# Gate words made during routing and laid side by side by ScalarE, the iota moved into the attention stage, tile counts summed onto the ranks by TensorE

### Which function is being tuned?

```python
# attention over 4 batches, 8 heads, 768 steps, head dim 48, gives x: 3072 tokens x 384
def _moe_ref(x, w_skip, w_gate, w1, w2):      # layer 1; layer 2 is the same without the skip and without "xc +"
    do_compute = x @ w_skip > 0
    xc = x[do_compute]
    logits = xc @ w_gate                      # 8 experts
    e_idx = np.argmax(logits, axis=1)
    probs = np.exp(logits - logits.max(-1, keepdims=True))
    probs /= probs.sum(-1, keepdims=True) + 1e-09
    gate_w = probs[np.arange(len(xc)), e_idx]
    for e in range(8):
        h = np.maximum(xc[e_idx == e] @ w1[e], 0.0)      # 384 -> 1024
        y[e_idx == e] = gate_w[e_idx == e, None] * (h @ w2[e])
    out[do_compute] = xc + y
```

### What does the change do?

- `gate_words` used to be one product on VectorE in `moe`, behind the table, in the order (tile, piece, column). Now VectorE makes it in `route`, while TensorE places the token numbers, in the order (piece, column, tile), and ScalarE copies it into the old order in two halves. TensorE does all 24 gate matmuls ahead of its first transpose of gathered rows; before, that transpose stood between the two halves.
- The big iota (128 x 3072 int16) on GpSimd moves from `route` of layer 1 to the end of the attention stage.
- `ps_rank` is laid out by expert, and a TensorE matmul of `ident` with `seen` adds the tile counts; TensorE waits for `seen` before its 48 warming transposes. On VectorE one `scalar_tensor_tensor` reads the sum; the subtraction for `base`, the multiplication for `first_place` and one addition on `pos` are gone (`base` is now the scan's output with a leading zero).
- The first two `w_lo` pieces of layer 1 move from `route` to `moe` on VectorE.

```diff
 # attention, gpsimd, after its last step
+            pool.wait_ge(row_done, STEPS)
+            pool.iota(iota[:], [[1, P], [0, STEPS]], base=0, channel_multiplier=0, allow_small_or_imprecise_dtypes=True)
 # route
+        words_by_column = sb("gate_words_by_column", [P, 3, NCOL, TILES], BF16)
-        ps_rank = ps_places[:, 0:TILES * E].rearrange("p (i e) -> p i e", e=E)
+        ps_rank = ps_places[:, 0:TILES * E].rearrange("p (e i) -> p e i", e=E)
 # route, gpsimd
+            pool.memset(n_tiles[:, 0:1], 0.0).then_inc(made, 1)
-                pool.iota(iota[:], [[1, P], [0, TILES]], base=0, channel_multiplier=0, **exact).then_inc(iota_made, 1)
 # route, tensor
-            pe.matmul(ps_rank, neg_lower[:], chosen[:], start=True, stop=True).then_inc(ranked, 1)
+            pe.matmul(ps_rank, neg_lower[:], chosen[:].rearrange("p i e -> p e i"), start=True, stop=False).then_inc(ranked, 1)
+            pe.wait_ge(seen_made, 1)
+            pe.matmul(ps_rank, ident[:], seen[:], start=False, stop=True).then_inc(ranked, 1)
             stay_warm(pe, ident, ps_spare[:], 6)
 # route, scalar, at its end
+            for n, half in enumerate(HALVES):
+                act.wait_ge(gates_spread, n + 1)
+                act.copy(gate_words[:, half, :, :].rearrange("p i w c -> p i (w c)"), words_by_column[:, :, :, half].rearrange("p w c i -> p i (w c)")).then_inc(gates_aside, 1)
 # route, vector
-            link(dve.tensor_reduce(n_tiles[:], over[:], AX.X, ALU.add))
-            link(dve.tensor_tensor_scan(tiles_incl[:], keep[:, 0, 1:1 + E], n_tiles[:], 0.0, ALU.mult, ALU.add))
-            link(dve.tensor_tensor(base[:], tiles_incl[:], n_tiles[:], ALU.subtract))
-            link(dve.tensor_scalar(first_place[:], base[:], float(P), None, ALU.mult))
-            link(dve.tensor_tensor(pos[:], ps_rank, seen[:].rearrange("p e i -> p i e"), ALU.add))
-            link(dve.tensor_tensor(pos[:], pos[:], first_place[:].unsqueeze(1).to_broadcast([P, TILES, E]), ALU.add))
+            link(dve.tensor_reduce(n_tiles[:, 1:1 + E], over[:], AX.X, ALU.add))
+            link(dve.tensor_tensor_scan(bases[:], keep[:, 0, 1:2 + E], n_tiles[:], 0.0, ALU.mult, ALU.add))
+            dve.wait_ge(ranked, 2)
+            link(dve.scalar_tensor_tensor(pos[:], base.unsqueeze(1).to_broadcast([P, TILES, E]), float(P), ps_rank.rearrange("p e i -> p i e"), ALU.mult, ALU.add))
             link(dve.tensor_tensor(pos[:], pos[:], chosen[:], ALU.mult))
...
-            if m == 0:
-                for n in range(2):
-                    W.lo(dve, 0, 0, n)
+            dve.wait_ge(gates_split, 5)
+            for half in HALVES:
+                wide = [P, 3, NCOL, half.stop - half.start]
+                dve.tensor_tensor(words_by_column[:, :, :, half], col_is[:, :, half].unsqueeze(1).to_broadcast(wide), pieces[:, :, half].unsqueeze(2).to_broadcast(wide), ALU.mult).then_inc(gates_spread, 1)
             dve.wait_ge(starts_made, 5 if m == 0 else 4)
             dve.wait_ge(placed, 1)
 # moe, tensor
             for n, some in enumerate(HALVES):
-                pe.wait_ge(gates_spread, n + 1)
+                pe.wait_ge(gates_aside, n + 1)
                 for i in range(some.start, some.stop):
                     ins = pe.matmul(ps_gates, row_hot[:, :, i], gate_words[:, i, :, :], start=(i == 0), stop=(i == TILES - 1))
-                if n == 0:
-                    turn_x(0, 0)
             ins.then_inc(gates_placed, 1)
+            turn_x(0, 0)
 # moe, vector, at its start
-            dve.wait_ge(gates_split, 5)
-            for some in HALVES:
-                wide = [P, some.stop - some.start, 3, NCOL]
-                dve.tensor_tensor(gate_words[:, some, :, :], col_is[:, :, some].rearrange("p c i -> p i c").unsqueeze(2).to_broadcast(wide), pieces[:, :, some].rearrange("p w i -> p i w").unsqueeze(3).to_broadcast(wide), ALU.mult).then_inc(gates_spread, 1)
             dve.wait_ge(routed, 1)
...
             if m == 0:
-                for n in range(2, W.N1):
+                for n in range(W.N1):
                     W.lo(dve, 0, 0, n)
```

More of the change, by code:

```diff
@@ L22, in stay_warm, with attention @@
             pe.transpose(spare, ident[:], ident[:])
-def attention(nc, r, k, v, w, u, W, x_rows, ident, w_g, lg, y_row, stored, load_gates, gates_loaded):
+def attention(nc, r, k, v, w, u, W, x_rows, ident, w_g, lg, y_row, stored, load_gates, gates_loaded, iota):
     B, H, S, D = r.shape
@@ L520, in route @@
             over_short = sb("over_short", [P, E, MOST])
[L521 to L524, removed]
+        n_tiles = sb("n_tiles", [P, 1 + E])
+        bases = sb("bases", [P, E + 1])
+        base, total = bases[:, 0:E], bases[:, E:E + 1]
         pos = sb("pos", [P, TILES, E])
@@ L534, in route @@
         made = sem("consts_made"); e_made = sem("e_iota_made")
-        st = sem("dve_step")
+        st = sem("dve_step"); seen_made = sem("seen_made")
         z_ready = sem("z_ready"); exp_done = sem("exp_done"); ch_ready = sem("chosen_ready"); ranked = sem("ranked")
-        limits_made = sem("limits_made"); words_made = sem("words_made"); iota_made = sem("iota_made"); own_words = sem("own_words"); tile_words = sem("tile_words"); rows_ready = sem("rows_ready"); col_equal = sem("col_equal"); placed = sem("placed"); gate_ready = sem("gate_ready"); gates_split = sem("gates_split"); starts_made = sem("starts_made"); routed = sem("routed"); last_added = sem("last_unit_added")
+        limits_made = sem("limits_made"); words_made = sem("words_made"); own_words = sem("own_words"); tile_words = sem("tile_words"); rows_ready = sem("rows_ready"); col_equal = sem("col_equal"); placed = sem("placed"); gate_ready = sem("gate_ready"); gates_split = sem("gates_split"); starts_made = sem("starts_made"); routed = sem("routed"); gates_spread = sem("gates_spread"); gates_aside = sem("gates_aside"); last_added = sem("last_unit_added")
         @block.sync
@@ L553, in _ @@
             pool.memset(keep[:], 1.0).then_inc(made, 1)
-            pool.wait_ge(made, 3)
+            pool.memset(n_tiles[:, 0:1], 0.0).then_inc(made, 1)
+            pool.wait_ge(made, 4)
             pool.affine_select(neg_lower[:], neg_lower[:], [[-1, P]], ALU.is_ge, 0.0, base=-1, channel_multiplier=1).then_inc(made, 1)
@@ L582, in _ @@
                 pool.memset(table[:, NCOL:table.shape[1], :], NOWHERE).then_inc(made, 1)
-                pool.wait_ge(made, 6 + len(fresh_rows))
+                pool.wait_ge(made, 7 + len(fresh_rows))
             if m == 0:
@@ L611, in _ @@
             pe.wait_ge(ch_ready, 1)
-            pe.wait_ge(made, 5)
+            pe.wait_ge(made, 6)
             pe.matmul(ps_tot, ones[:], chosen[:].rearrange("p i e -> p e i"), start=True, stop=True)
-            pe.matmul(ps_rank, neg_lower[:], chosen[:], start=True, stop=True).then_inc(ranked, 1)
+            pe.matmul(ps_rank, neg_lower[:], chosen[:].rearrange("p i e -> p e i"), start=True, stop=False).then_inc(ranked, 1)
+            pe.wait_ge(seen_made, 1)
+            pe.matmul(ps_rank, ident[:], seen[:], start=False, stop=True).then_inc(ranked, 1)
             stay_warm(pe, ident, ps_spare[:], 6)
@@ L669, in _ @@
             dve.wait_ge(ranked, 1)
-            link(dve.tensor_tensor_scan(seen[:].rearrange("p e i -> p (e i)"), keep[:].rearrange("p e i -> p (e i)"),
-                                        ps_places[:, TILES * E:2 * TILES * E], 0.0, ALU.mult, ALU.add))
+            dve.tensor_tensor_scan(seen[:].rearrange("p e i -> p (e i)"), keep[:].rearrange("p e i -> p (e i)"),
+                                   ps_places[:, TILES * E:2 * TILES * E], 0.0, ALU.mult, ALU.add).then_inc(seen_made, 1)
+            dve.wait_ge(seen_made, 1)
             count = seen[:, :, TILES - 1:TILES].to_broadcast([P, E, LIMITS])
-            dve.wait_ge(made, 5)
+            dve.wait_ge(made, 6)
             dve.wait_ge(limits_made, 3 if m == 0 else 6)
             link(dve.tensor_tensor(over[:], count, limit[:].unsqueeze(1).to_broadcast([P, E, LIMITS]), ALU.is_gt))
-            link(dve.tensor_reduce(n_tiles[:], over[:], AX.X, ALU.add))
-            link(dve.tensor_tensor_scan(tiles_incl[:], keep[:, 0, 1:1 + E], n_tiles[:], 0.0, ALU.mult, ALU.add))
-            link(dve.tensor_tensor(base[:], tiles_incl[:], n_tiles[:], ALU.subtract))
-            link(dve.tensor_scalar(first_place[:], base[:], float(P), None, ALU.mult))
-            link(dve.tensor_tensor(pos[:], ps_rank, seen[:].rearrange("p e i -> p i e"), ALU.add))
-            link(dve.tensor_tensor(pos[:], pos[:], first_place[:].unsqueeze(1).to_broadcast([P, TILES, E]), ALU.add))
+            link(dve.tensor_reduce(n_tiles[:, 1:1 + E], over[:], AX.X, ALU.add))
+            link(dve.tensor_tensor_scan(bases[:], keep[:, 0, 1:2 + E], n_tiles[:], 0.0, ALU.mult, ALU.add))
+            dve.wait_ge(ranked, 2)
+            link(dve.scalar_tensor_tensor(pos[:], base.unsqueeze(1).to_broadcast([P, TILES, E]), float(P), ps_rank.rearrange("p e i -> p i e"), ALU.mult, ALU.add))
```

(28 more changed lines are left out.)

### What does the profiler show before the change?

One profiled execution on the slowest core, in us unless ns is written; L12 is line 12 of the kernel. 1 busy time (PEld: TensorE's weight loads), 2 busy tenths in 40 slices (PEclk: granted clock), 3 DMA queues, 4 the chain that ended last, 5 costly groups with the idle time before them and its releaser, 6 DMA issues. The chain is left out here.

```text
span 568.0 us, 15979 instructions
## 1 busy us (share of the span) xinstructions
PE 532.8 (94%) x5507; PEld 504.1 (89%) x5508; DVE 387.9 (68%) x831; ACT 256.0 (45%) x714; POOL 261.5 (46%) x372
## 2 busy tenths in 40 slices
PE   4899999997699999999998799999999999999994
PEld 4789998986599999999986689999999999999993
DVE  5788888876988878888855837464746564637331
ACT  1233333333367656777742036362736352626230
POOL 5987778755444554444413452322433413324241
PEclk9999999997599999999998889999999999999998
DMA  9888999967087875674569514544444444111101
GB/s 153 144 168 169 166 166 167 168 216 282 25 263 248 258 241 194 224 258 131 137 220 325 155 55 145 171 143 156 163 162 158 163 144 149 47 48 42 41 2 41
DMA packets 114129, 89.59 MB, mean 158 GB/s; under 512 B 80672, under 2 KB 104931, under 8 KB 114080
## 3 DMA queue, kind: packets, MB, share of 16 engines
q1 hardware_dynamic: 105744, 73.96, 45.8%
q0 software_dynamic: 7776, 14.82, 9.4%
q10 hardware_dynamic: 560, 0.20, 0.2%
HBM read 80.44 MB, written 13.27 MB: 165 GB/s over the span
## 5 line engine op out<-in xcount | busy, mean ns | idle before, releaser
L774 DVE TENSOR_TENSOR w_lo<-w_raw,w_hi 128x384 fp32r<-128x384 f32 (+1 forms) x224 | 129.9, 606 | 3.7 <-ACT w_hi L769 3.6
L769 ACT CAST w_hi<-w_raw 128x384 fp32r<-128x384 f32 (+1 forms) x224 | 120.1, 566 | 4.3 <-issue 4.3
L1132 PE MATMUL e_ps_h<-e_x_hi,w_hi 128*128 128x192 f32 (+3 forms) x384 | 119.4, 311 | 1.0 <-ACT e_h_lo L1287 0.5
L1133 PE MATMUL e_ps_h<-e_x_lo,w_hi 128*128 128x192 f32 (+3 forms) x384 | 119.3, 311 | 0.0
L1134 PE MATMUL e_ps_h<-e_x_hi,w_lo 128*128 128x192 f32 (+3 forms) x384 | 119.2, 310 | 0.0
L1386 DVE SCALAR_TENSOR_TENSOR e_h_lo<-e_ps_h,e_h_hi 128x128 fp32r<-128x128 f32 (+1 forms) x192 | 70.2, 395 | 43.5 <-ACT e_h_hi L1288 35.7
L1132 PE MATMUL e_ps_y<-w_hi,e_h_hi 128*128 128x384 f32 x272 | 95.6, 352 | 0.0
L1134 PE MATMUL e_ps_y<-w_hi,e_h_lo 128*128 128x384 f32 x272 | 91.4, 336 | 0.0
L1133 PE MATMUL e_ps_y<-w_lo,e_h_hi 128*128 128x384 f32 x272 | 91.4, 336 | 0.0
L1132 PEld LDWEIGHTS e_ps_h<-e_x_hi,w_hi 128*128 128x128 f32 x384 | 72.7, 189 | 2.9 <-issue 0.9
L1134 PEld LDWEIGHTS e_ps_h<-e_x_hi,w_lo 128*128 128x128 f32 x384 | 72.7, 189 | 0.9
(11 more groups left out here) (207 smaller groups left out, 934.1 us busy)
## 6 DMA issues: line engine op xcount, KB each, us to landing
w_raw<-in_moe_w_dram SPq DMA_DIRECT2D x32, 1536.0 KB, 7.2
r_in<-in_r_dram SPq DMA_DIRECT2D x24, 192.0 KB, 3.2
k_in<-in_k_dram SPq DMA_DIRECT2D x24, 192.0 KB, 3.9
v_in<-in_v_dram SPq DMA_DIRECT2D x24, 192.0 KB, 4.0
x_rows<-rows SPq DMA_DIRECT2D x24, 192.0 KB, 3.4
w_raw<-x_rows SPq DMA_DIRECT2D x4, 768.0 KB, 7.1
e_late_x<-x_rows SPq DMA_DIRECT2D x2, 768.0 KB, 6.3
x_in<-x_rows,e_ent_in POOLq DMA_INDIRECT x33, 3.1
```

What stands on the lines that cost most here:

```text
L769: act.copy(self._of(self.hi1[par], self.hi2[par], n), self._of(self.raw1[par], self.raw2[par], n)).then_inc(self.hi_done[par], 1)
L774: eng.tensor_tensor(self._of(self.lo1[par], self.lo2[par], n), self._of(self.raw1[par], self.raw2[par], n), self._of(self.hi1[par], self.h ...
L1132: pe.matmul(o, s_hi, m_hi, start=(k == 0), stop=False)
L1133: pe.matmul(o, s_hi, m_lo, start=False, stop=False)
```

### How fast was the old version?

| | before |
|---|---|
| median of 3 runs | 571.41 us |
| the profiled execution: time, span | 569.74 us, 568.0 us |
| busy: TensorE, VectorE, ScalarE, GpSimd | 532.8, 387.9, 256.0, 261.5 us |
| mean granted TensorE clock, share of full speed | 0.966 |
| route 1: first instruction, table written, first expert product | 132.3, 147.6, 157.88 us |
| route 2: first instruction, table written, first expert product | 307.1, 321.3, 334.67 us |
| VectorE on the base, layer 1: L679, L680, L682 | 0.17, 0.17, 0.36 us |
| TensorE granted clock in 144 to 156 us, and in 158 to 168 us | 0.50, 1.00 |

### What happened to the run time?

The edit saved 0.82% of the run time.

| | before | after |
|---|---|---|
| median (before and after side by side, 6 runs each) | 571.33 us | 567.22 us (564.48 to 567.81) |
| ratio after / before | | 0.9918, 95% interval 0.9897 to 0.9940 |
| the profiled execution's span | 568.0 us | 564.9 us |
| mean granted TensorE clock, share of full speed | 0.966 | 0.971 |
| layer 1: route's start to table written, to first expert product | 15.35, 25.60 us | 16.55, 24.27 us |

The change is faster by 4.1 us. The spans of the two profiles, one execution of each kernel, differ by 3.1 us, and the marks share this out: route 1 starts 1.39 us later (attention, discussed with the third experiment), its start to the first product takes 1.33 us less, layer 1's products up to route 2 0.55 less, route 2's start to its first product 2.62 less, and the rest is equal within 0.01.

A forecast was written before the change was run, and what follows sets the result against it. TensorE sets the end and waits at both layers' starts for the table, then the gathered rows. Layer 1 -3.2 and layer 2 -3.1 make -6.3; 0.5 kept for moved stalls leaves -5.8: 565.6 us, range 563.6 to 569.3.

The forecast's parts named there:

- Gathers held up by VectorE's products: Behind the table: gate-word products slow descriptor making; without them the last needed gather starts about 3 us (layer 1), 4 (layer 2) earlier.
- Table of layer 1 at its old time within 0.3 us, of layer 2 about 0.5 us later: In the routes: warming transposes, 6.17 us long, start later behind `seen`; layer 1 saves the iota's time, layer 2 has none.
- The iota costs about 1.5 us of VectorE's time in layer 1: Route 1: VectorE's small operation under the iota took 1.86 us, layer 2's like one 0.18; about 1.5 us come off.
- ScalarE's copies, about 1.5 us each, end before TensorE is free: ScalarE's copies of the gate words: about 1.5 us each, ending before TensorE is free.
- The 24 gate matmuls, now wholly ahead of the first transpose, take 0.5 us back in layer 2: TensorE, before the first transpose: the gate matmuls (2.7 us) take some 0.5 us back in layer 2, none in layer 1.
- Sum: Both layers' starts: layer 1 -3.2, layer 2 -4.1 + 0.5 + 0.5 = -3.1, together -6.3 us.
- The 0.5 us held back for stalls moved later: Allowance kept from the summed -6.3 us for stalls moved later, leaving -5.8 us.
- What comes forward at a layer's start is kept to the end: Both layers' starts: whatever brings the first expert product forward should be kept to the end, which TensorE sets.
- The way to slower: First gathers slow for being first, not for VectorE; the warming transposes' delays stay, ending near 572.6 us; slower 0.06.

The follow-up runs named there:

- the third experiment: The kernel before with only the big iota moved from layer 1's route to the end of the attention stage: 570.6 us, ratio 0.9975 (0.9948 to 1.0003).

### Why was the prediction right, and where it was not?

The forecast was faster, 565.6 us in a range of 563.6 to 569.3. Measured were 567.22 us against 571.33. The direction and the main cause were right, the gain was forecast 1.7 us too large. **The main cause:** behind the table (the list of rows by expert that the routing writes), GpSimd's first indirect gathers of each layer had run beside VectorE's long gate-word products and took 3.19 and 2.04 us in layer 1, 3.53 and 2.55 in layer 2. With the products moved ahead of the table they take 1.22, 1.50, 1.10 and 1.02, and the time from the table to the first expert product falls by 2.53 us (10.25 to 7.72) and 4.08 us (13.35 to 9.27). Running the old products again behind the table, into a tile that nobody reads, brought the gathers back to 3.23, 2.21, 3.58 and 2.72 us, the stretches back to 10.35 and 13.73, and the time to 574.5 us in one run, of which 1.5 us come from a later table in layer 2. The gate-word part alone gave 568.52 us against 571.54, with the gathers equally short.

Point by point:

- **Gathers held up by VectorE's products: right.** The last needed gather of layer 2 was forecast to start 4 us earlier after the table and starts 3.97 us earlier (8.27 to 4.30). For layer 1 the "about 3 us" was too much: only one gather precedes the last there, and its start moved by 1.97 us (3.78 to 1.81). The Trainium skill, page "SBUF — State Buffer", section "Who interferes with whom", says that a VectorE instruction with two SBUF inputs contends with a GpSimd instruction that reads SBUF. Both hold for the products and for gathers that read the table, and the trace agrees (3.23 us with the products there, 1.22 without). The same section tells of a probe in which `tensor_tensor` did not stall a DMA; here a `tensor_tensor` did hold up an indirect one, and the measurement decides.
- **Table of layer 1 at its old time within 0.3 us, of layer 2 about 0.5 us later: wrong, and this is the step that failed.** It came 1.20 and 1.46 us later. The prediction saw that TensorE's 48 warming transposes would now start behind the counts, and by when in layer 1, but gave them their old 6.17 us, the length in one trace. They took 7.39 and 6.60 us, and 6.60 to 8.06 in all eight loops that stood behind the counts. In layer 1 this is the whole delay; in layer 2 it is 0.59 us of the 0.96 by which the table missed its forecast, and the rest is that the loop starts 1.83 us later after the route's start, where it used to end only 0.8 us before the placing matmuls began. In layer 1 TensorE idles 0.98 us ahead of the added matmul, and its granted clock stays at 0.50 until after 142, where it had left 0.50 by 138. Whether that idling delays the clock is not shown: with the gate-word part alone the loop began without it and took 8.17 us. What is shown is what the place of the loop costs. The counts part alone cost 3.3 us (574.86 us against 571.54), and with 24 transposes in place of 48 the changed kernel took 563.59 us, with the tables 2.77 and 1.60 us earlier. The Trainium skill, page "TensorE: Matmul & The Clock Gate", section "What's actually happening", says that the same kernel can run a different number of matmuls cold from one run to the next. The traces agree: the 48 transposes of layer 2 took 6.01 us before the change, 5.40 with the gate-word part alone and 7.72 with the iota alone, three kernels that do not differ in that loop or ahead of it in the route.
- **The iota costs about 1.5 us of VectorE's time in layer 1: right.** Moved alone, it brought the table forward by 1.56 us, with no clear difference in time (570.60 us against 571.54). In the whole change this is spent on waiting for the transposes: the placing matmuls begin some 3.4 us after VectorE has made the first row one-hots.
- **ScalarE's copies, about 1.5 us each, end before TensorE is free: the size was wrong, the conclusion held by luck.** They took 2.6 us each in layer 1 and 3.1 in layer 2. They read with a stride, which is the likely reason, but no run took the stride away. They did not delay the changed kernel only because its table was late. Where the table was not late, TensorE waited for them: 0.93 and 1.27 us with the gate-word part alone. The two delays overlap, and this is one reason why the parts do not add up: alone they gave -3.0 (gate words), +3.3 (counts) and -0.9 us (iota, within noise), together -4.1.
- **The 24 gate matmuls, now wholly ahead of the first transpose, take 0.5 us back in layer 2: they did not.** The last transposes of rows still waited for the last gather (0.25 us in the trace), and from that gather's start to the first product it took 4.97 us, where it took 5.08.
- **Sum.** Route start to first product was forecast at 6.3 us less over the two layers and measured at 3.95 (1.33 + 2.62). The missing 2.35 us are the two tables, 2.16 us later than forecast (1.20 + 0.96), and a remainder of 0.19. That this is so small is luck: behind the table the forecast was 3.2 and 3.6 us less, measured were 2.53 and 4.08, two misses of 0.67 and 0.48 us that nearly cancel. The 0.5 us held back for stalls moved later did not show in this trace, where layer 1's products took 0.55 us less.
- **What comes forward at a layer's start is kept to the end: true of layer 2, not of layer 1.** From layer 2's first product to the end the eight profiles agree within 0.1 us. With the gate-word part alone layer 1's first product came 1.85 us earlier after the route's start, and its products up to route 2 then took 1.96 us longer.
- **The way to slower** (the gathers slow for being first) did not come about: the first gather is still the first and takes 1.22 us.

### What carries over to other kernels?

Where GpSimd issues an indirect DMA that others wait for, keep long VectorE operations with two SBUF inputs, as these products were (2.5 to 3.0 us each), out of that stretch, and look at the duration of the DMA instruction itself, which shows the hold-up (3.2 us beside, 1.2 without). A warming loop has a length in instructions, not in time: the same 48 transposes took 5.40 to 8.17 us here. When such a loop is put behind a wait, work out its end for the longest of these lengths and hold it against the point where the real work is ready. And price a copy by one with the same access pattern, not by its element count alone (1.5 us expected, 2.6 measured).

### What did the runs show of the hardware that was not expected?

- With the old gate-word products run again behind the table, cutting them into 24 pieces of 0.34 to 0.41 us each freed the first gathers wholly (1.26 us for 3.23), but in that same run two gathers beside trains of 0.5 to 0.6 us float32 `tensor_tensor` operations took 4.50 and 3.87 us; in the seven other profiles the longest of these later gathers took 1.87 us. The first of the two had started 0.09 us after such a train began, in the kernel before one started 0.36 us after and took 1.09 us. What decides between the two was not tested.
- The same 48 transposes took 5.40 to 8.17 us over the seven profiles that have them, by when the granted clock rose from 0.50 to 1.00. Both ends come from one kernel, the one with the gate-word part alone: 8.17 us in layer 1, where the clock was 0.50 until after 140, and 5.40 in layer 2, where it was 1.00 from the start. With the iota moved alone the loop of layer 2 took 7.72 us and the table came 0.75 us later, with no change there.
- ScalarE's copy of 1368 bf16 elements per partition, read at a stride of 24 elements, took 2.58 us, 1.9 ns per element; six casts of 512 adjacent float32 elements took 3.20 us, 1.0 ns per element. VectorE's gate-word product fell from 2.53 to 0.83 us for 1368 elements when its order was turned so that its reads had no stride. Neither pair differs in the stride alone.
